# Attention, mixture of experts and feed-forward in one kernel: scatters, weight splits and first loads put in another order

**Profiler page.** How to read it: one execution, slowest core, us unless ns; L and a number is a source line. 1 busy time by engine, 2 the same in 40 slices (tenths; PEclk the granted TensorE clock), 3 DMA queues, 4 the chain that set the end, 5 groups by cost and what they waited for, 6 DMA issues and landing times.

```text
span 1031.9 us, 19876 instructions
## 1 busy us (share of the span) xinstructions
PE 997.0 (97%) x8098; PEld 886.2 (86%) x8098; DVE 411.1 (40%) x879; ACT 230.3 (22%) x537; POOL 414.6 (40%) x276
## 2 busy tenths in 40 slices
PE   5989769999999999999999999999999999999998
PEld 5767659899999899999999888999999999999997
DVE  2467734322222131222222146535445445354333
ACT  4656621211111111111111112111111111111111
POOL 3456543996572909375582937300101001000000
PEclk9999979999999999999999999999999999999999
DMA  9778782956271616436251445110101011100000
GB/s 200 177 202 211 225 292 104 281 167 214 83 231 47 215 60 182 136 113 204 83 173 51 133 125 163 42 52 21 41 30 41 20 43 40 40 1 1 31 1 31
DMA packets 106793, 116.23 MB, mean 113 GB/s; under 512 B 27616, under 2 KB 74208, under 8 KB 106720
## 3 DMA queue, kind: packets, MB, share of 16 engines
q1 hardware_dynamic: 88672, 75.36, 25.5%
q10 hardware_dynamic: 12288, 20.98, 5.9%
q0 software_dynamic: 5760, 18.88, 5.6%
HBM read 76.13 MB, written 39.06 MB: 112 GB/s over the span
## 4 chain that ended last, share of the span: by engine, by line
PE 91%; DMA 3%; DVE 2%; SPq 1%; issue 1%; POOL 1%; ACT 0%; ACTq 0%; DVEq 0%; POOLq 0%
PE PS L1512 22%; PE PS L1528 22%; PE PS L1639 19%; PE PS L1623 19%; PE PS L1496 2%; PE PS L1397 2%; PE PS L1317 1%; PE PS L1376 1%; DMA x_sorted<-x_cur,slot_cur 1%; PE PS L1360 1%; DMA x_in<-x_sorted 1%; SPq L467 1%; PE PS L1573 1%; POOL x_sorted L661 1%; DMA k_later<-in_k_dram 1%
## 5 line engine op out<-in xcount | busy, mean ns | idle before, releaser
L1528 PE MATMUL PS<-W,hs_room 128*128 128x512 f32 x960 | 245.7, 399 | 0.0
L1512 PE MATMUL PS<-xs,W 128*128 128x256 f32 (+1 forms) x1536 | 244.4, 310 | 0.7 <-issue 0.7
L1512 PEld LDWEIGHTS PS<-xs,W 128*128 128x128 f32 x1536 | 234.8, 189 | 11.4 <-issue 1.4
L1639 PE MATMUL PS<-W,gs 128*128 128x512 f32 x864 | 217.1, 396 | 0.9 <-DVE gs L1250 0.9
L1623 PE MATMUL PS<-x2s,W 128*128 128x384 f32 x1152 | 216.6, 337 | 0.0
L1623 PEld LDWEIGHTS PS<-x2s,W 128*128 128x128 f32 x1152 | 201.3, 188 | 7.2
L1528 PEld LDWEIGHTS PS<-W,hs_room 128*128 128x128 f32 x960 | 174.8, 188 | 33.1
L643 POOL TENSOR_TENSOR W<-stage,ones_f 128x1024 fp32r<-128x1024 f32 x76 | 144.0, 1894 | 144.4 <-PE PS L1528 138.3
L1639 PEld LDWEIGHTS PS<-W,gs 128*128 128x128 f32 x864 | 161.4, 188 | 31.7 <-issue 1.6
L645 POOL TENSOR_TENSOR W<-stage,W 128x1024 fp32r<-128x1024 f32 x76 | 182.2, 2397 | 6.0
L1108 DVE SCALAR_TENSOR_TENSOR hs_room<-PS,hs_room 128x256 fp32r<-128x256 f32 (+1 forms) x128 | 62.9, 491 | 294.4 <-ACT hs_room L822 294.3
(11 more groups left out here) (132 smaller groups left out, 558.2 us busy)
## 6 DMA issues: line engine op xcount, KB each, us to landing
stage<-in_moe_w_dram SPq DMA_DIRECT2D x64, 512.0 KB, 4.2
y_sorted<-y_sb ACTq DMA_DIRECT2D x40, 256.0 KB, 3.0
x_in<-x_sorted ACTq DMA_DIRECT2D x38, 256.0 KB, 4.8
x_sorted<-zeros SPq DMA_DIRECT2D x7, 1280.0 KB, 7.6
vD<-in_v_dram SPq DMA_DIRECT2D x72, 64.0 KB
out_dram<-o_sb SPq DMA_DIRECT2D x18, 256.0 KB, 2.1
stage<-in_moe_w_in_dram SPq DMA_DIRECT2D x8, 512.0 KB, 3.7
stage<-in_moe_w_out_dram SPq DMA_DIRECT2D x8, 512.0 KB, 3.8
```

What stands on the lines that cost most here:

```text
L1512: last = nc.tensor.matmul(HP_[:, c % 2, 0:n], W[:, par, 0, b, at:at + P], xs[part][:, a, kd, :], start=start, stop=(kd == KD - 1 and (a, b ...
L1528: last = nc.tensor.matmul(Y[:, first + t, :], hs[:, c % 2, a, t * P:(t + 1) * P], W[:, par, 1, b, c * DM:(c + 1) * DM], start=(c == 0 and ...
L1639: last = nc.tensor.matmul(OP[:, tt, :], gs[:, c % 2, a, tt * P:(tt + 1) * P], W[:, 1, c // FC, b, at:at + DM], start=(c == 0 and (a, b) == ...
```

**Starting point.**

| what | value |
|---|---|
| time, median of 3 (lowest to highest) | 1042.52 us (1040.47 to 1042.87) |
| the profiled execution: its time, its span | 1033.62 us, 1031.9 us |
| TensorE busy | 997.0 us, 97% of the span |
| GpSimd busy, VectorE busy | 414.6 us, 411.1 us |
| first attention matmul | 5.11 us |
| first expert matmul | 148.93 us |
| TensorE busy and granted clock, 110 to 115 us | 5.00 us, 1.00 |
| the same, 120 to 125 us | 2.07 us, 1.00 |
| the same, 135 to 140 us | 1.96 us, 1.00 |
| the same, 140 to 145 us | 2.63 us, 0.53 |
| the same, 145 to 150 us | 3.52 us, 0.50 |
| the same, 150 to 155 us | 5.00 us, 0.61 |
| the same, 300 to 500 us | 200.00 us, 1.00 |

**Task.**

```python
def _attn_ref(q, k, v):                      # window of 64 keys
    scores = scale * np.matmul(q, k.transpose(0, 1, 3, 2))
    rel = pos[:, None] - pos[None, :]
    mask = (rel >= 0) & (rel < window)
    scores = np.where(mask, scores, -1000000000.0)
    attn = softmax(scores)                   # max subtracted, 1e-9 added to the sum
    return np.matmul(attn, v)

def _moe_ref(x, w_gate, w_noise, noise, w1, w2):   # N, D, E, F = 2304, 512, 8, 1024
    noisy_logits = x @ w_gate + np.log1p(np.exp(x @ w_noise)) * noise
    top2 = np.argpartition(-noisy_logits, 2, axis=1)[:, :2]
    top2_w = softmax over the two
    for e in range(E):
        for k in range(2):
            mask = top2[:, k] == e
            h = np.maximum(x[mask] @ w1[e], 0.0)
            out[mask] += top2_w[mask, k, None] * (h @ w2[e])

def _moe2_ref(x, w_in, w_out):               # d_ff 2048
    h = x @ w_in
    g = h * np.clip(h + 3.0, 0.0, 6.0) / 6.0
    return g @ w_out
```

**Modification.**

- Each lot has a scatter semaphore of its own (`x_sent[n]`), and a lot no longer waits for the one before it.
- A scatter is followed by a quartered weight split, or by `pause()`, a copy of 128 x 512 to a tile that nothing reads, so that scatters stand apart. The eight scatters of lot 2 come in one sequence after iteration 15, ahead of `keep_x` for tiles 14 to 17.
- `zeros` is filled first, and TensorE multiplies it nine times before the first q and k are there.
- The queue of SyncE issues q and k of chunks 1 and 2 ahead of V and the gate weights; later q and k are issued in two consecutive iterations. ScalarE moves the third turned piece before its first exponentials.
- Two of the four fills of `y_sorted` with zeros move behind the first expert's loads.
- Iteration 18 is taken apart: its work and the rank of lot 3 go between the transposes of the first expert's blocks.

```diff
-    ZERO_AT = (14, 15, 16, 17)
-
-    SCATTER_AT = {8: (((0, 0),), ((0, 1),)), 9: (((1, 0),), ((1, 1),)), 10: (((2, 0),), ((2, 1),)),
-                  12: (((3, 0),), ((3, 1),)), 13: (((4, 0),), ((4, 1),)), 14: (((5, 0),), ((5, 1),)),
-                  15: (((6, 0),), ((6, 1), (7, 0), (7, 1))), 16: (((8, 0), (8, 1)), ((9, 0), (9, 1))),
-                  17: (((10, 0), (10, 1)), ())}
+    PIECES = 4
+    ZERO_AT = (15, 16)
+    ZERO_PARTS = 4
+    SCATTER_AT = {8: 0, 9: 1, 10: 2, 12: 3, 13: 4, 14: 5, 15: 6}
+    WARM = 9
...
+        def wait_sent(eng, first, last):
+            for n in range(first, last + 1):
+                eng.wait_ge(x_sent[n], 32 * LOTS[n][1])
...
             load_qk(1, both)
-            load_v(0)
-            load_v(1)
+            load_qk(2, both)
             for n, w in enumerate((wg, wn)):
                 sp.dma_start(wgn[:, :, n * E:(n + 1) * E], w.rearrange("(k p) e -> p k e", p=P)).then_inc(s_small, 16)
-            load_qk(2, both)
-            load_v(2)
+            for t in range(3):
+                load_v(t)
...
-                if T >= 3 and T % 2 == 1 and (T + 5) // 2 < CHUNKS:
-                    load_qk((T + 5) // 2, both)
+                if T >= 3 and (T + 5) // 2 < CHUNKS:
+                    load_qk((T + 5) // 2 if T % 2 else (T + 4) // 2, both[1 - T % 2:][:1])
...
             load_expert(1, 0, QCH)
+            for n in range(len(ZERO_AT), ZERO_PARTS):
+                zero_y(n)
             sp.wait_ge(pads_ready, 1)
...
+            def split_hi(parity, c, pieces=1):
+                n = CH // pieces
+                for at in (slice(i * n, (i + 1) * n) for i in range(pieces)):
+                    last = nc.gpsimd.tensor_tensor(chunk_at(parity, c, 0)[:, at], stage[:, c % STAGES, at],
+                                                   ones_f[:].broadcast_to([P, n]), ALU.mult)
+                last.then_inc(w_half, 1)
...
                     pool.wait_ge(x_kept, lot_end(n) + 1)
-                    if n:
-                        pool.wait_ge(x_sent, sent(n - 1))
...
+            def pause():
+                pool.wait_ge(paused, pauses[0])
+                pauses[0] += 1
+                nc.gpsimd.tensor_copy(idle[:], x_cur[:, 0]).then_inc(paused, 1)
+
+            for T in range(2, max(SCATTER_AT) + 1):
                 keep_x(T - 2)
...
+                if T in SCATTER_AT:
+                    scatter(SCATTER_AT[T], 0)
+                if T in SPLIT_AT:
+                    first_there(SPLIT_AT.index(T))
+                    split_hi(0, SPLIT_AT.index(T), PIECES)
+                elif T in SCATTER_AT:
+                    pause()
+                if T in SCATTER_AT:
+                    scatter(SCATTER_AT[T], 1)
+                if T in SPLIT_AT:
+                    split_lo(0, SPLIT_AT.index(T), SPLIT_AT.index(T) + 1, PIECES)
+
+            for t in range(LOTS[FIRST_LOT][0], LOTS[FIRST_LOT + 1][0]):
+                for k in range(2):
+                    pause()
                     scatter(t, k)
...
             move_first(1)
+            move_first(2)
             exps(0)
-            move_first(2)
...
+            nc.vector.memset(zeros[:], 0.0).then_inc(s_zero, 1)
...
-            for j in range(PARTS[0][1]):
-                x_lo(0, j, Y[:, j, :])
+
+            x_lo(0, 0, Y[:, 0, :])
+            move_ga(TILES - 2)
+            x_lo(0, 1, Y[:, 1, :])
+            move_lg(TILES - 2)
+            x_lo(0, 2, Y[:, 2, :])
+            route(NB - 2, 5)
+            route(NB - 2, 6)
+            route(NB - 2, 7)
...
+            pe.wait_ge(s_zero, 1)
+            for _ in range(WARM):
+                nc.tensor.matmul(GP, zeros[:], zeros[:], start=True, stop=True, skip_group_check=True)
...
-            for T in range(LOOP[1], TILES + 1):
+            for T in range(LOOP[1], TILES):
                 iteration(T)
...
+            times_v(TILES - 1)
+            gate_sum(TILES - 3)
+            transpose_x(TILES - 2)
+            turn_x(0, 0, Y[:, 0, :])
+            rank(NB - 2, TILES)
+            turn_x(0, 1, Y[:, 1, :])
+            gate_parts(TILES - 2)
+            turn_x(0, 2, Y[:, 2, :])
             gate_sum(TILES - 2)
             transpose_x(TILES - 1)
```

More of the change, by code:

```diff
@@ L130, in attention_moe_ffn @@
     xT = over("xT", [P, KD, P])
+    idle = over("idle", [P, DM])
     masks_in = over("masks_in", [P, (LOOP[1] - LOOP[0]) // LOOP_TILES, LOOP_TILES, P], BF16)
@@ L261, in attention_moe_ffn @@
         x_kept = sem("x_kept")
+        paused = sem("paused")
         raw_first = [sem(f"raw_first{i}") for i in range(2)]
@@ L283, in attention_moe_ffn @@
         lg_moved = sem("lg_moved")
-        x_sent = sem("x_sent")
+        x_sent = [sem(f"x_sent{n}") for n in range(NB)]
         m_all = sem("m_all")
@@ L409, in lot_end @@
             return LOTS[n][0] + LOTS[n][1] - 1
-        def sent(n):
-            return 32 * (lot_end(n) + 1)
+        def wait_sent(eng, first, last):
+            for n in range(first, last + 1):
+                eng.wait_ge(x_sent[n], 32 * LOTS[n][1])
         def lead(n):
@@ L477, in zero_y @@
             def zero_y(n):
-                a, b = (FEWEST + (MOST - FEWEST) * m // len(ZERO_AT) for m in (n, n + 1))
+                a, b = (FEWEST + (MOST - FEWEST) * m // ZERO_PARTS for m in (n, n + 1))
                 sp.dma_start(y_sorted[a * P:b * P, :].rearrange("(p j) (k d) -> p (j k) d", p=P, d=P),
@@ L510, in _ @@
                     sp.dma_start(noise_sb[:], noise.rearrange("(t p) e -> p t e", p=P)).then_inc(s_small, 16)
-                if T in FIRST_AT:
-                    load_first(FIRST_AT.index(T))
+                for c in range(SCH):
+                    if FIRST_AT[c] == T:
+                        load_first(c)
                 if T == 6:
@@ L547, in _ @@
             load_expert(1, 0, QCH)
+            for n in range(len(ZERO_AT), ZERO_PARTS):
+                zero_y(n)
             sp.wait_ge(pads_ready, 1)
             pad(0, 0, 0, PARTS[1][1])
-            sp.wait_ge(x_sent, sent(NB - 1))
+            wait_sent(sp, 0, NB - 1)
             sp.wait_ge(padded[0], 16 + 1)
@@ L637, in _, with chunk_at, split_lo @@
                         nc.gpsimd.tensor_copy(masks_in[part, (T - LOOP[0]) // LOOP_TILES, (T - LOOP[0]) % LOOP_TILES], masks[part, 2 * s + 1]).then_inc(m_all, 1)
-            def split(parity, c, n, halves):
[L640 to L645, removed]
+            def chunk_at(parity, c, a):
+                return W[:, parity, c // QCH, a, (c % QCH) * CH:(c % QCH + 1) * CH]
+            def split_hi(parity, c, pieces=1):
[4 more added lines that the diff above has]
+                last.then_inc(w_half, 1)
+            def split_lo(parity, c, halves, pieces=1):
+                pool.wait_ge(w_half, halves)
+                n = CH // pieces
+                for at in (slice(i * n, (i + 1) * n) for i in range(pieces)):
+                    last = nc.gpsimd.tensor_tensor(chunk_at(parity, c, 1)[:, at], stage[:, c % STAGES, at],
+                                                   chunk_at(parity, c, 0)[:, at].bitcast(F32), ALU.subtract)
+                last.then_inc(w_ready, 1)
+            def split(parity, c, n, halves):
+                split_hi(parity, c)
+                split_lo(parity, c, halves)
             def split_set(m, parity):
@@ L658, in scatter @@
                     pool.wait_ge(x_kept, lot_end(n) + 1)
-                    if n:
-                        pool.wait_ge(x_sent, sent(n - 1))
                 pool.indirect_dma_start(out=x_sorted,
                                         out_offset=bass.IndirectOffsetOnAxis(ap=slot_cur[:, k, t:t + 1], axis=0),
-                                        in_=x_cur[:, t, :], in_offset=None).then_inc(x_sent, 16)
+                                        in_=x_cur[:, t, :], in_offset=None).then_inc(x_sent[n], 16)
             pool.wait_ge(m_all, 5)
@@ L668, in keep_x, with first_there @@
                 nc.gpsimd.tensor_copy(x_cur[:, t], x_new[:, t % RB]).then_inc(x_kept, 1)
-            def split_first(c):
+            def first_there(c):
                 pool.wait_ge(stage_full[c % STAGES], 16 * (c // STAGES + 1))
@@ L674, in split_first @@
                     pool.wait_ge(ld_full, 4)
-                split(0, c, c, c + 1)
-            for T in range(2, TILES):
-                keep_x(T - 2)
-                now, later = SCATTER_AT.get(T, ((), ()))
-                for t, k in now:
-                    scatter(t, k)
[L682 to L688, removed]
+            pauses = [0]
+            def pause():
[3 more added lines that the diff above has]
+            for T in range(2, max(SCATTER_AT) + 1):
+                keep_x(T - 2)
+                if T in SCATTER_AT:
[12 more added lines that the diff above has]
+                    pause()
+                    scatter(t, k)
+            for t in range(max(SCATTER_AT) - 1, TILES - 1):
+                keep_x(t)
             keep_x(TILES - 1)
@@ L694, in _ @@
             pool.wait_ge(lg_full, TILES + 1)
```

(28 more changed lines are left out.)

**Forecast.** TensorE was taken to be busy nearly without a gap from the first expert matmul, so only that start (148.93 us) could move. Gains of 3 us (beginning) and 4.5 us (end of attention) made 7.5 us: 1035 us, range 1030 to 1040.5 us.

**Outcome.** Run time went down by 0.75%.

The kernel after takes 1034.54 us (median of 9, 1031.51 to 1038.56) against 1042.7 us before (median of 9, 1040.47 to 1045.27): ratio 0.9925, 95% interval 0.9905 to 0.9944. It is faster by 0.75%.

What follows compares the result with a forecast made beforehand.

Steps and rivals of the forecast that it cites:

- 4.5 us at the end of attention: End of attention: last scatter of lot 2 about 3.5 us earlier, landing and load back maybe 1 us shorter together.
- A pause only spends time.: GpSimd's scatters of lot 2: a pause adds 0.62 us and some issue time, eight about 14.5 us, spending half the removed wait.
- The removed wait for lot 1 is worth 3.5 us.: End of attention: without GpSimd's 8.00 us stop, lot 2's last scatter starts near 131.6 us, about 3.5 us gained despite pauses.
- late slots as a way to a slower kernel: Before lot 2's scatters: slots coming late would end slower, 1046 us; chance of slower 0.05, shared with another case.
- The start is worth 3 us.: Start of attention: 1.7 us from zeros raising TensorE's clock, 1.3 us from earlier move and loads; 3 us.
- TensorE still starts the experts at the low clock, so nothing is gained there.: Start of the experts: TensorE still idles before the blocks arrive, so its clock is low there; no gain.
- Landing and load back get 1 us shorter.: End of attention: with fewer bytes in flight, last scatter's landing and the load back may be 1 us shorter together.

**Why the forecast time was met and its reasons were not.**

**The time.** Forecast were 1035 us and a gain of 7.5 us; measured were 1034.54 us and 8.2 us. The direction, the size and the place were right: the experts' matmuls start 6.2 us earlier than in the second profile of before, and from there to the end the two differ by 0.4 us. The two terms that made up the sum, 3 us at the start and 4.5 us at the end of attention, were not: neither is what the runs found, and the time was met by luck.

**The main cause** is that the scatters no longer go out in one unbroken series. With the pauses between scatters left out and everything else kept, the kernel took 1042.52 us, as before (ratio 1.0000, 0.9981 to 1.0020, against 0.9925 with them). In that run VectorE stood 9.45 us and ScalarE 10.35 us for a release without a name, from soon after the series of eight scatters began until 1.9 us after its last one ended, and TensorE waited 7.80 us for VectorE. The kernel before shows such waits in its second profile, taken after the forecast (8.6 and 5.33 us); the kernel after shows none. In the three other profiles with pauses VectorE's waits of this kind are 0, 2.2 and 4.0 us together; in the six without pauses taken after the first of before they are 7.0 us or more together. Two of the four fills of `y_sorted` moved out of attention are the second part: put back, with the pauses in place, the kernel took 1039.71 us (0.9961). The two do not add up to the whole by themselves: pauses and a semaphore per lot in the kernel before gave 1040.95 us (0.9979). The order of the scatters, the quartered splits and iteration 18 taken apart were not tried alone. Nor does a run tell whether the distance between scatters does it or the copy that makes it.

**"A pause only spends time."** The forecast counted eight pauses as a cost of about half of the removed wait. The arithmetic was nearly right: forecast were 14.5 us for the series, and it took 13.4 us with them and 9.9 us without. The step that failed was to look at GpSimd alone. Its 3.5 us came at a price of about 10 us on two other engines, which the profile that the forecast read could not show: its execution took 1033.62 us, where the timed ones of that kernel took 1040.47 us or more.

**"The removed wait for lot 1 is worth 3.5 us."** GpSimd's stop was real (7.83 us in the first profile of before, 7.56 us in the second), but only in the first was it on the chain of waits. In the second the chain goes through 8.61 us of VectorE's wait without a name, and from there to the experts through no scatter. Taken away alone in the kernel before, with a semaphore per lot, the wait gave 1041.8 us, ratio 0.9992 (0.9973 to 1.0010): nothing measurable, and VectorE stood 8.5 us in waits without a name. The forecast also had the last scatter of lot 2 start at 131.6 us, with the slots there at 119 us as in the first profile. In the kernel after, the slots were there at 127.74 us and the last scatter started at 140.44 us; in the second profile of before it was 129.14 us and 140.81 us. So beside the second profile the removed wait and the pauses together moved that scatter by 0.4 us. The forecast had named late slots as a way to a slower kernel; they were late, and the kernel was not slower. A wait on the chain is worth its length only if what it held back can run.

**"The start is worth 3 us."** With the zeros, the order of the first loads and ScalarE's order as before, the kernel took 1035.29 us, 0.8 us more than with them, which is within the noise. The interval of the ratio (0.9905 to 0.9961) would still allow 3 us (0.995), but nothing bears them out. The zeros did raise the speed: the third group of 32 turns took 0.64 us, where the same group took 1.12 us before. Then TensorE stopped for 2.03 us with no release, the granted clock fell to 0.50 (1.2 GHz), and the first group of turns behind the start began at 23.49 us, against 22.19 us in the first profile of before. What the low clock costs is seen in the 1.95 us for 32 score matmuls that take 1.04 us at the full clock. The Trainium skill, "TensorE: Matmul & The Clock Gate", section "Part 1: The HAM clock gate (the 'warmup' mystery)", says that a block in hardware sets the clock by how busy TensorE has been; the trace agrees, in that the clock was full after the zeros and half behind the stop.

**"TensorE still starts the experts at the low clock, so nothing is gained there."** In the profile of the kernel after, the granted clock is 1.00 from 145 to 160 us, and the first 12 matmuls of the experts take 2.33 us. In the first profile of before they took 4.18 us on the chain, at 0.50 to 0.61. That is about 2 us that the forecast left out. The second profile of before has 2.32 us for them, so it is no steady part of the gain.

**"Landing and load back get 1 us shorter."** The last scatter landed 4.33 us after its start, against 4.62 us in the first profile of before, and the load back took 4.96 us, against 4.50 us: together no shorter. The load back was issued behind an attention copy of ScalarE, which ended 0.06 us after the last scatter had landed.

**What a wait without a name is** can be told in part. The two engines waited for TensorE: VectorE for scores, ScalarE for transposed probabilities. With the pauses left out the profile shows these as ended at 136.41 and 138.62 us, and the trace records their releases at 144.87 and 144.97 us, 8.5 and 6.4 us later. In the three other kernels whose eight scatters went out with nothing between them, the release of the scores came 6.9, 8.3 and 7.0 us after their end; in the kernel after, 1.2 us. The profile models the ends of matmuls, so either the matmuls or their release were late; which, stays open.

Bytes are not the reason: with a quarter of the bytes in the last eight scatters and no fills, the DMA engines were busy 21% of the time at 63 GB/s, and VectorE still stood 7.16 us and ScalarE 10.50 us. It goes with the time in which GpSimd issues scatters one behind another. In the five profiles in which the scatters of lot 2 ran to their end with no such wait of GpSimd, ScalarE came back 1.2 to 1.9 us after that end and VectorE between 1.2 us before and 1.9 us after it. With a semaphore per lot alone, GpSimd itself had to wait 0.91 us for the scores amid its scatters; their release is recorded 0.65 us after it had ended its last scatter, and all three engines came back. That the scatters hold the release back is the reading that fits this; no run shows how.

One thought is that the engines wait for their next block of instructions. The Trainium skill, "Runtime: NRT & Kernel Launch", section "Instruction fetch mechanics", says that each sequencer fetches its instructions in blocks of 16 KiB through a DMA queue and that crossing a block is mostly hidden. The trace agrees on the size (52 packets and 0.85 MB on the instruction queue of the kernel after, about 16 KB each). In each of the four kernels whose eight scatters went out with nothing between them, one such packet starts within 0.3 us of the end of the scores, takes 0.9 to 1.6 us, and the queue moves no other before both waits are over. So bytes of instructions still under way are not what they waited for; a fetch could only have to do with it in another way. The Trainium skill, "DMA: Bandwidth & Descriptors", section "SWDGE vs HWDGE vs iDMA", says that each DMA engine takes turns between its inner queues. The traces agree as far as they go: the packet took 1.58 us where the engines were 93% busy and 1.42 us where they were 21% busy.

**What to carry to other kernels.**

When GpSimd issues several indirect DMAs in a row, look at the other engines in that stretch for waits that the profile puts down to no engine and no named queue, compare the end of what they read with the moment at which they go on, and try a short piece of other GpSimd work between the scatters before making the series denser. Compare the profiled execution's own time with the timed ones first: where it lies outside them, take a second profile before a forecast is built on its waits. A stop on the chain of waits is a candidate, not a gain, until a run without it alone has been timed.

**What was not expected of the hardware.**

- Eight scatters of 128 rows, one every 1.28 us, went with VectorE and ScalarE standing 7 to 10.5 us; one every 1.78 us, with a copy between them, went with 0 to 4.0 us for VectorE and none of this kind for ScalarE.
- TensorE's scores showed as ended 6.9 to 8.5 us before their release was recorded, in the four kernels whose eight scatters had nothing between them.
- The length of that wait hardly follows the traffic: VectorE's was 9.45 us with the DMA engines 93% busy from 130 to 140 us (282 GB/s), 7.16 us with them 21% busy (63 GB/s), and ScalarE's 10.35 and 10.50 us.
- Two executions of the same kernel before had their first expert matmul at 148.93 and 159.05 us, and from there 883.0 and 880.4 us to the end: the difference between the two arises in the first 160 us, and 2.6 of its 10.1 us are given back behind.
